# Attention that comes out transposed, with fading, gates and reciprocals moved behind the matmuls

## What was changed

From chunk 1 on the values and the state are the stationary side (66 columns are loaded, 42 of them a head's own) and the weighted scores and the queries the moving one (128 columns), so that the result stands with dimensions on partitions. The state term goes into `tbank` without its fading factor; VectorE multiplies the bank by a factor broadcast from DRAM and adds the value term. The key-value products of the new state move to a call of their own, `keep`, in the middle of a pair, into the bank of the scores. A quad's scores alternate, head by head, with the attention of the quad before. The results go out to DRAM as 40 rows and a row of normalisers, and come back once a chunk as `xT`'s rows; reciprocals are taken for the chunk at once, broadcast through DRAM, and multiplied with the gates in six 128x512 operations. Turning is left to chunk 0.

```diff
@@ sync
+            def ship(c, k):
+                b, half, slot = k // QPB, k % QPB, k % 2
+                r0 = slot * 2 * 32
+                sp.wait_ge(s["evacuated"], quad(c, k) + 1)
+                sp.dma_start(n_d[c, half * HQ:(half + 1) * HQ, b, :].unsqueeze(0),
+                             y_t[r0 + DIM:r0 + EN, :].rearrange("o (h t) -> o h t", t=L)).then_inc(y_out[slot], 16)
+                sp.dma_start(y_d[c, half * HQ * DIM:(half + 1) * HQ * DIM, b * L:(b + 1) * L].rearrange("(h d) t -> d h t", d=DIM),
+                             y_t[r0:r0 + DIM, :].rearrange("d (h t) -> d h t", t=L)).then_inc(y_out[slot], 16)
...
+            def bring_r(c):
+                sp.wait_ge(s["r_out"], 16 * c)
+                for u in range(3):
+                    for half in range(2 if u == 2 else 1):
+                        for h, a, z in head_rows(u):
+                            sp.dma_start(f32(xT[half * REM + a:half * REM + z, u, 1, :]),
+                                         r_d[c, h].partition_broadcast(z - a)).then_inc(x_in[u], 16)
+            def bring_x(c):
+                bring_gates(c)
+                bring_n(c)
+                bring_y(c)
+                send_r(c)
+                bring_r(c)
...
@@ sync, body: stack_state(c) and bring_x(c) come first, then the loads of the quads
@@ tensor
+            def keep(c, k):
                 n, slot = quad(c, k), k % 2
...
+                for j in range(PAIRS):
+                    last = mm(across(sbank[0:PAIR, 0:HQ * DN])[:, :, j, :],
+                              kw_s[:, slot, j * PAIR:(j + 1) * PAIR], values(slot, 2 * j, 2 * DN), True, True)
+                last.then_inc(s["kept_in"], 1)
+            def attend(c, k, scoring):
...
                 for h in range(HQ):
-                    hs, hd = slice(h * L, (h + 1) * L), slice(h * DN, (h + 1) * DN)
-                    last = mm(ybank[:, hd], sc_s[:, slot, hs], vn_s[:, slot, h, :], True, True)
-                    if not first:
-                        last = mm(ybank[:, HQ * DN + h * DN:HQ * DN + (h + 1) * DN], q_st[:, slot, hs],
-                                  c_st[:, h % 2, k, h // 2, :], True, True)
-                if not final(c):
-                    for j in range(PAIRS):
-                        last = mm(across(ybank[0:PAIR, 2 * HQ * DN:3 * HQ * DN])[:, :, j, :],
-                                  kw_s[:, slot, j * PAIR:(j + 1) * PAIR], vn_s[:, slot, 2 * j:2 * j + 2, :], True, True)
-                last.then_inc(s["attended"], 1)
+                    hs = slice(h * L, (h + 1) * L)
+                    mm(tbank[0:DW, hs], state_cols(k, h), q_st[:, slot, hs], True, True)
+                    last = mm(ybank[0:DW, hs], values(slot, h, DW), sc_s[:, slot, hs], True, True)
+                    if h == HQ - 1:
+                        last.then_inc(s["attended"], 1)
+                    if scoring:
+                        score(c, k + 1, h)
@@ tensor, body
                     if i >= 1:
                         block1_out(c, i - 1)
                         if more:
-                            attend(c + 1, i - 1)
-                    if more:
-                        scores(c + 1, i)
+                            attend(c + 1, i - 1, True)
...
                 for j in range(M_TILES):
                     hidden_triple(c, j)
                     if j >= 1:
                         block2_out(c, j - 1)
-                    if more and j >= M_TILES - 3:
-                        turn(c + 1, j - (M_TILES - 3))
@@ scalar, body
                 for j in range(M_TILES):
                     left_copy(c, AB_TILES + j)
...
                     hidden_hi(c, AB_TILES + j)
...
-                    if more and j >= M_TILES - 3:
-                        x_hi(c + 1, j - (M_TILES - 3))
+                    if more and j == 2:
+                        for u in range(3):
+                            x_gate(c + 1, u)
+                    if more and j == 3:
+                        x_hi(c + 1, 0)
+                        x_hi(c + 1, 1)
+                    if more and j == 4:
+                        x_hi(c + 1, 2)
@@ vector
             def evacuate(c, k):
...
-                dve.tensor_tensor(mine_h, y3(1), since, ALU.mult).then_inc(s["scaled"], 1)
...
-                dve.tensor_tensor(mine_h, mine_h, y3(0), ALU.add).then_inc(s["evacuated"], 1)
+                dve.tensor_tensor(e_s[:, slot, :], tbank[0:EN, :], e_s[:, slot, :], ALU.mult).then_inc(s["faded"], 1)
+                wait(dve, y_out[slot], 32 * ((c - 1) * (QUADS // 2) + k // 2))
+                dve.wait_ge(s["faded"], split(n) + 1)
+                dve.tensor_tensor(y_t[r0:r0 + EN, :], e_s[:, slot, :], ybank[0:EN, :], ALU.add).then_inc(s["evacuated"], 1)
...
+            def x_opening(c, u):
+                dve.wait_ge(x_in[u], x_loads(u) * c)
+                dve.wait_ge(s["opened"], 3 * (c - 1) + u + 1)
+                mine = x_raw[:, u, :]
+                dve.scalar_tensor_tensor(out=mine, in0=mine, scalar=1.0, in1=f32(xT[:, u, 1, :]), op0=ALU.add,
+                                         op1=ALU.mult).then_inc(s["x_open"], 1)
+            def x_whole(c, u):
+                dve.wait_ge(s["x_open"], 3 * (c - 1) + u + 1)
+                dve.tensor_tensor(x_raw[:, u, :], x_raw[:, u, :], f32(xT[:, u, 0, :]), ALU.mult).then_inc(s["x_raw_ok"], 1)
@@ vector, body, triples
-                    if more and j >= M_TILES - 3:
-                        x_lo(c + 1, j - (M_TILES - 3))
+                    if more and j == 1:
+                        normalisers(c + 1)
+                    if more and j == 3:
+                        for u in range(3):
+                            x_opening(c + 1, u)
+                        for u in range(3):
+                            x_whole(c + 1, u)
+                    if more and j == 4:
+                        x_lo(c + 1, 0)
+                        x_lo(c + 1, 1)
+                    if more and j == 5:
+                        x_lo(c + 1, 2)
```

More of the change, by code:

```diff
@@ L53 @@
 Z_ROWS = 96
+DW = 66
+VW = HQ * DN + DW - DN
+EN = DIM + 1
+FROM_1 = QUADS
 REST = CHUNKS - 1
@@ L252, in w3_low, with turn_bank, values, state_cols @@
             return w3_split[:, t]
-        def turn_bank(c, u):
-            return [sbank, ybank, ring[1]][u] if isinstance(c, int) and c == 0 else tbank
+        def turn_bank(u):
+            return [sbank, ybank, ring[1]][u]
+        def values(slot, h, n):
+            return vn_s[:, slot, h * DN:h * DN + n]
+        def state_cols(k, h):
+            o = (h % 2) * (CW // 2) + (k * PAIRS + h // 2) * DN
+            return c_st[:, o:o + DW]
+        def head_rows(u):
+            rows = [(h, max(h * DIM, u * P) - u * P, min((h + 1) * DIM, (u + 1) * P) - u * P) for h in range(HEADS)]
+            return [r for r in rows if r[1] < r[2]]
+        def x_loads(u):
+            return 16 * (1 + len(head_rows(u))) * (2 if u == 2 else 1)
+        def faded_in(c, k):
+            return 16 * ((c - 1) * (QUADS // 2) + k // 2 + 1)
         def split_dst(pc):
@@ L632, in last_product, with scores_ready @@
                 return mm(dsts[1][:], w[:, h[1]], lo, False, True)
-            def scores(c, k):
-                n, slot = quad(c, k), k % 2
+            def scores_ready(c, k):
+                n = quad(c, k)
                 pe.wait_ge(s["k_ok"], split(n) + 1)
@@ L638, in scores, with score @@
                 wait(pe, s["weighted"], n)
[L639 to L642, removed]
+                if (k == 0 and not (isinstance(c, int) and c == 1)) or (k > 0 and not final(c)):
+                    pe.wait_ge(s["kept"], split(n))
+            def score(c, k, h):
+                hs = slice(h * L, (h + 1) * L)
+                last = mm(sbank[:, hs], k_st[:, hs], q_st[:, k % 2, hs], True, True)
+                if h == HQ - 1:
+                    last.then_inc(s["scored"], 1)
             def first_scores(k):
@@ L687, in turn, with hidden_pair @@
                 last.then_inc(s["turned"], 1)
-            def hidden_pair(c, i):
+            def hidden_pair(c, i, keeping):
                 for side in range(2):
                     n = 2 * i + side
+                    if side == 1 and keeping:
+                        keep(c + 1, i - 1)
                     if n < 2:
@@ L853, in body @@
                         pieces_done(pe, "ab", 0, FF1, N_FIRST)
-                    hidden_pair(c, i)
+                    hidden_pair(c, i, more and i >= 1 and not final(c + 1))
                     if i >= 1:
@@ L1169, in normaliser, with update_state @@
-            def normaliser(c, k):
-                n = quad(c, k)
+                dve.tensor_copy(fade_now[:], fades[:, c - 1, :]).then_inc(s["now_ok"], 1)
+            def update_state(c, k):
+                n = quad(c, k)
+                if k == 0:
+                    dve.wait_ge(s["now_ok"], c)
+                dve.wait_ge(s["kept_in"], split(n) + 1)
+                for j in range(PAIRS):
+                    mine = state[:, :, k, j, :]
```

(3 more changed lines are left out.)

311 lines of the change are left out of this document (205 added, 106 removed).

## What the kernel has to compute

```python
def _attn_ref(q, k, v, i_gate, f_gate, o_gate):
    ...
    for t in range(S):
        kt, vt, qt = (k[:, :, t], v[:, :, t], q[:, :, t])
        m_new = np.maximum(f_gate[:, :, t] + m, i_gate[:, :, t])
        f_stab = np.exp(f_gate[:, :, t] + m - m_new)
        i_stab = np.exp(i_gate[:, :, t] - m_new)
        m = m_new
        C = f_stab[:, :, None, None] * C + i_stab[:, :, None, None] * np.einsum('bhd,bhe->bhde', vt, kt)
        n = f_stab[:, :, None] * n + i_stab[:, :, None] * kt
        h_tilde = np.einsum('bhde,bhe->bhd', C, qt)
        nq = np.einsum('bhd,bhd->bh', n, qt)[:, :, None]
        denom = np.maximum(np.abs(nq), 1.0)
        o = 1.0 / (1.0 + np.exp(-o_gate[:, :, t]))
        y[:, :, t] = o * h_tilde / denom
    return y.astype(np.float32)

def _moe_ref(x, w1, w2, w3, w_out):
    return ((x @ w1) * (x @ w2) @ w3) @ w_out        # 320 -> 1024 -> 1024 -> 320

def _moe2_ref(x, w1, w2, w3, w_out):
    return np.maximum(np.maximum(x @ w1, x @ w2), x @ w3) @ w_out   # 320 -> 768 -> 320
```

## The kernel as it stood

| what | value |
|---|---|
| median of 3 executions | 684.14 us (683.98 to 685.26) |
| span of the profiled execution | 683.6 us |
| TensorE busy, matmuls | 675.2 us, 99% |
| TensorE weight loads | 566.1 us, 83% |
| VectorE busy | 399.6 us, 58% |
| ScalarE busy | 291.6 us, 43% |
| GpSimd busy | 133.1 us, 19% |
| granted clock of TensorE | 9 of 10 or more in all 40 slices |
| chain that ended last | PE 96%, DMA 2%, DVE 1% |

### Its profile

The page is one execution under the profiler, slowest core; times in us unless marked ns, Lnnn a source line. Parts: engine busy times, 40 slices in busy tenths (PEclk is TensorE's granted clock), DMA queues, the critical chain, the costliest instruction groups (busy, mean ns, idle before and its releaser), DMA issues.

```text
span 683.6 us, 10708 instructions
## 1 busy us (share of the span) xinstructions
PE 675.2 (99%) x3487; PEld 566.1 (83%) x3487; DVE 399.6 (58%) x857; ACT 291.6 (43%) x610; POOL 133.1 (19%) x161
## 2 busy tenths in 40 slices
PE   8999999999999999999999999999999999999997
PEld 6798888888888888888888888888888888888785
DVE  7589988744766724667743676753566743322423
ACT  1666766424555322645422665422645422222211
POOL 4433333330243200134200043200023100000000
PEclk9999999999999999999999999999999999999999
DMA  7888775261455210545410355410154100100001
GB/s 235 271 246 233 179 204 162 60 172 39 120 133 153 70 38 1 143 125 123 117 38 0 97 130 145 126 38 0 57 139 124 45 0 1 39 0 1 0 1 38
DMA packets 39078, 65.71 MB, mean 96 GB/s; under 512 B 4180, under 2 KB 21908, under 8 KB 39044
## 3 DMA queue, kind: packets, MB, share of 16 engines
q1 hardware_dynamic: 38532, 64.57, 34.7%
q10 hardware_dynamic: 512, 0.70, 0.3%
HBM read 58.00 MB, written 4.03 MB: 91 GB/s over the span
## 4 chain that ended last, share of the span: by engine, by line
PE 96%; DMA 2%; DVE 1%; ACT 0%; issue 0%; SPq 0%; DVEq 0%; ACTq 0%
PE ring L579 56%; PE acc L579 24%; PE ybank L579 10%; PE sbank L579 3%; DMA qk_s<-in_qkT 1%; PE tbank L579 1%; PE tbank L686 1%; DMA w1o_raw<-in_wout 1%; DVE gm L1201 0%; DVE hid L1220 0%; ACT gm L882 0%; SPq L372 0%; DVEq L73 0%; ACT left L882 0%; ACT stage L882 0%
## 5 line engine op out<-in xcount | busy, mean ns | idle before, releaser
L579 PE MATMUL ring<-x1T,mx_hi 128*128 128x512 f32 x432 | 152.7, 394 | 0.5 <-ACT left L882 0.5
L579 PE MATMUL ring<-xT,ab_hi 128*128 128x512 f32 x384 | 136.6, 396 | 0.0
L535 POOL TENSOR_TENSOR decay_s<-decay_s,causal 128x512 f32<-128x512 f32 x41 | 54.4, 1328 | 345.5 <-DMA qk_s<-in_qkT 334.6
L882 ACT ACTIVATE gm<-hid 128x512 fp32r<-128x512 f32 x84 | 53.1, 632 | 160.1 <-DVE hid L1220 123.5
L579 PE MATMUL acc<-gm,wp 128*128 128x512 f32 x384 | 96.9, 395 | 0.0
L579 PEld LDWEIGHTS ring<-x1T,mx_hi 128*128 128x128 f32 x432 | 81.1, 188 | 18.5 <-ACT left L882 0.9
L882 ACT ACTIVATE left<-ring 128x512 f32<-128x512 f32 x84 | 50.0, 595 | 90.8 <-PE ring L579 90.7
L1201 DVE TENSOR_TENSOR gm<-hid,gm 128x512 fp32r<-128x512 f32 x84 | 59.5, 708 | 47.1 <-ACT gm L882 47.1
L579 PEld LDWEIGHTS acc<-gm,wp 128*128 128x128 f32 x384 | 71.7, 188 | 16.0
L579 PEld LDWEIGHTS ring<-xT,ab_hi 128*128 128x128 f32 x384 | 72.2, 188 | 14.8 <-DVE hid L1208 0.3
L579 PE MATMUL ring<-x1T,mx_lo 128*128 128x512 f32 x216 | 84.1, 389 | 0.0
(11 more groups left out here) (165 smaller groups left out, 952.6 us busy)
## 6 DMA issues: line engine op xcount, KB each, us to landing
qk_s<-in_qkT SPq DMA_DIRECT2D x40, 480.0 KB
decay_s<-phi_d SPq DMA_DIRECT2D x41, 256.0 KB, 4.4
kg_s<-in_kg SPq DMA_DIRECT2D x40, 160.0 KB, 5.5
vn_s<-in_vn SPq DMA_DIRECT2D x48, 84.0 KB, 2.0
w_raw<-in_w3T SPq DMA_DIRECT2D x7, 512.0 KB, 5.7
out_y<-stage SPq DMA_DIRECT2D x11, 256.0 KB, 2.2
c_st<-c_part SPq DMA_DIRECT2D x24, 105.0 KB
stage<-in_wmax SPq DMA_DIRECT2D x6, 384.0 KB, 4.1
```

Source lines behind the costliest of these rows:

```text
L535: pool.tensor_tensor(d4, d4, causal[:].unsqueeze(1).broadcast_to([P, HQ, L]), ALU.add).then_inc(s["masked"], 1)
L579: return pe.matmul(o, l, r, start=start, stop=stop)
L882: return act.activation(o, i, ACT.Copy)
```

## On the chip

The kernel now needs 5.7% more time.

The changed kernel takes 722.6 us (median of 4, 720.6 to 727.23) against 684.06 us before: a ratio of 1.057, 95% interval 1.0545 to 1.0596. It is 5.7% slower. The profiled execution spans 718.9 us, 35.3 us more than before.

What follows compares the result with a forecast made beforehand. The prediction took TensorE as the bound (busy 99% of the span, 96% of the chain that ended last), counting TensorE time removed less waits created: 684.1 - 8 - 4 + 6 = 678 us; it predicted 677.5 us, 669 to 685.

Steps and rivals of the forecast that it cites:

- TensorE's saving on the attention: Attention of a quad with scores and key-value products: 2.02 us falls to 1.80, saving 8 us of TensorE over forty quads.
- The rival named in the forecast: Small float32r records no faster than float32: each quad loses 0.2 us, 692 us with waits; slower by over 0.2%: chance 0.17.
- The turns that go, 4 us over five chunks: Three turns a chunk go, about 0.4 us each; the last only becomes waiting, so two of three save 4 us.
- ScalarE standing in order at the six long operations before it frees the hidden bank: Behind the fourth triple, TensorE waits 1 to 1.4 us for the hidden bank, 5 to 7 us over five chunks.
- The trips through DRAM should fit into block 2, about 40 us: The trips through DRAM were expected to fit into block 2, about 40 us; the sum has no cost for them.
- Later weight loads in chunk 0 may cost 1 us: In chunk 0, weight loads come later than before, which may cost 1 us.

## Looking back

### Why the prediction was wrong

The change was forecast to take 677.5 us (669 to 685) and took 722.6 us. (Each chunk has a block 1, eight pairs of hidden tiles, and a block 2, six triples; the attention of the next chunk runs beside them.)

**TensorE's saving on the attention: right.** The forecast was that a quad's attention and scores, with its key-value products, fall from 2.02 us to about 1.80 us, since 66 columns are loaded and 128 moved, and the score's load hides beside a long float32 matmul. Four heads with scores take 1.38 us (1.42 forecast), and a pair with its quad fell from 7.57 to 7.32 us; the blocks 1 that carry the attention of chunks 2 to 5 became 5.9 us shorter. The sum held better than its parts: with the scores put behind them four heads took 1.04 us, where the forecast had 0.29 a head or 1.16, and the scores 0.48 us; alternating they added 0.34 us where 0.24 to 0.28 were forecast. The float32 price of 0.116 us was read from matmuls that also loaded 128 columns; with 66 loaded a head's three records took 0.26 us together, so part of that price was the load's. That the sum came out is in part luck. The rival named in the forecast, that the small float32r matmuls move 128 columns no faster than float32 ones and each quad loses 0.2 us, did not happen.

**The turns that go, 4 us over five chunks: right for the turns, not for the block.** A triple without a turn takes 7.31 us, with one 7.73, and from the fifth output product to the sixth it is 2.59 us before and in the best version, so the third turn did only turn into waiting. But up to its first output product block 2 took 11.54 us instead of 10.98: TensorE comes there earlier, since the last quad's attention became shorter, and its weight loads now wait for VectorE's low part of block 2's input (0.33 and 0.41 us). Even in the best version a block 2 of chunks 1 to 3 is only 0.3 us shorter than before.

**ScalarE standing in order at the six long operations before it frees the hidden bank: right, a little less than forecast.** 5 to 7 us were forecast; the records show five waits of 0.84 to 1.01 us, 4.7 us in all. With ScalarE's two high parts put behind the release, and nothing else changed, they were gone, and the kernel took 715.3 us.

**"The trips through DRAM should fit into block 2, about 40 us": the step that failed, in four of the five chunks.** The normalisers go out, and their reciprocals have to be taken and brought back. The 40 us were there, and the answer would have been back in time. It was called for late: on the one load queue, which works in program order, the call stood behind ten issues (6.8 us) and behind the wait for the state's low part. VectorE, in program order too, waited up to 8.1 us and 27.9 us in all, and TensorE 11.5 us behind it, for which the sum had nothing. With the call put first alone VectorE's wait was 1.0 us and the kernel took 714.6 us.

**"Later weight loads in chunk 0 may cost 1 us": the term that was mis-sized most.** Chunk 0 lost 29.1 us. 15.9 us of them lie in block 1: the loads of three weight pieces moved from 55.3 to 65.6 us, behind loads that wait for chunk 0's last result and behind six stackings of the state, and their trip grew from 7.1 to 14.3 us. ScalarE waited 13.8 us, TensorE 11.6 us. With the pieces back in their old place alone the kernel took 713.5 us and block 1 of chunk 0 70.0 us instead of 77.6; TensorE then waited 4.9 us for the stacked state. 13.2 us lie in block 2: the last pieces stood behind the shipping of results (putting them ahead alone gave 716.0 us), and the normalisers' wait was longest there, 6.3 us of TensorE.

**Left out of the sum: what a wait costs beyond itself, and the place of the key-value products.** Behind its waits of 11.6, 6.3 and 1.9 us TensorE was granted 0.50 of its clock and worked about 10 us at it, an estimated 5 us of the loss. And the key-value products, put in the middle of a pair, ask for VectorE's weighted scores too early: 6.4 us over eight waits. Three matmuls later the wait of 0.75 us in each chunk was gone and block 1 of chunks 1 to 3 took 58.8 instead of 59.65 us.

**The main cause.** Most of the slowdown is the order of issues on the single load queue, together with two engines that wait in order behind it, not the price of the new matmuls. Undoing the three orders of loads and the one of ScalarE, without touching the new matmuls, brought 722.6 down to 691.0 us; the four gains, taken singly, add up to the whole (0.0475 and 0.0476 in the ratio, a comparison good to about 0.01). Further moves of the same kind (in chunk 0 the state ahead of the fading loads and the second of these later, the gates earlier, the reciprocals sent out ahead of fetching the results, the key-value products three matmuls later) brought 680.9 us, 0.7% less than the kernel before (ratio 0.9927, 0.9902 to 0.9952). In that version TensorE is busy for 662.8 us, 12.4 us less than before. So the saving on TensorE was real. The sign of the result came from what the sum put at 1 us and at nothing.

**Open.** In the best version chunk 0's block 1 still takes 65.1 us against 61.7 us, and starts 1.6 us later. Moving the key-value products later only moved the waits. An attempt to see the share of the added traffic, with a second broadcast per quad, slowed the issuing itself and settles nothing. Releasing the bank first gained 7 us where its waits were 4.7 us; some 2 us more are a stretch at half the clock in chunk 2 that did not occur.

### What to carry to other kernels

When a change adds transfers to a queue that works in program order, write the queue out with the wait and the issue time of every entry (0.25 to 0.8 us each here) and ask what now stands ahead of the oldest loads; bytes and trip times alone do not show it. Call a small answer on which an engine will stand before the large loads that nobody needs yet, and let an engine release a bank before it waits for something new. A removed wait has to be looked for again one step on: here the one for the pieces came back in part at the state, and the one for the normalisers at the reciprocals. And a wait can cost more than its length: behind three of them TensorE was granted half its clock.

### What the runs showed of the hardware

The number of stationary columns has a step. With 66 columns, alternating with tiles of 128, a head of four records takes 0.35 us; with 64 it takes 0.68 us and with 42 0.66 us, 41 to 48 us over this program. Fewer columns were slower; why is not shown.

The order of small matmuls matters, which fits loads that hide in part beside moving columns: scores of 128 by 128 columns cost 0.12 us each in a row, but only 0.085 us each (1.38 less 1.04 us, over four) when each stood behind a head's float32 records and ahead of a load of 66 columns.

TensorE's granted clock fell to 0.50, its lower level of 1.2 GHz, during or behind three of its waits (11.6, 6.3 and 1.9 us), and matmuls of 512 columns then came every 0.43 us instead of 0.23. Waits of 1.57 and 1.69 us for the same operation in chunks 1 and 3 were not followed by it.

Issuing a DMA is not free on its queue: six stackings of 105 KB took 4.6 us to issue, twelve broadcasts of reciprocals 5.4 us, and a 23-row broadcast behind a 41-row one up to 4.9 us. The Trainium skill, DMA: Bandwidth & Descriptors, Issuing engines are not separate DMA queues, calls the time to initiate a DMA usually small relative to the DMA itself. For one issue that holds here, 0.35 us to issue the normalisers' load and 2.3 us until it landed; but the ten issues ahead of it took 6.8 us, three times its trip.
